# Weight transfers of the first tile regrouped, and Silu in place of sigmoid and product in the paired tiles

## What was changed

In the first tile: the quarters of a set's weights are placed as `(j q n)` instead of `(q j n)` (j is one of the two groups that share a set), so that a store to `combined` has one DMA where it had two, with 2 KB in one piece a partition and group where it had 512 B; casting and subtracting permute on the way. The gated sums' loads and stores are issued by GpSimd. The four wide sets' sums are loaded by SyncE after the first tile, in the space `y_in` that the plain weights leave free, and made by GpSimd in gated groups 1 to 8 of pair 1; their split parts pass through `y_ops`. In the pairs: Silu replaces Sigmoid on ScalarE, the products by the gate go on VectorE (c11) and GpSimd (c12), and the waits on them become waits on the curve. The first and the last tile keep Sigmoid. Semaphores of the squares' steps are merged.

```diff
@@ -131,7 +131,9 @@
     assert GROUPS == 20 and SETS * 2 == GROUPS
-    SET_DMAS = 64
+    SET_DMAS, RAW_DMAS = 32, 64
+    WIDE_SETS = UP2
+    GATED_SETS = GV
     set_place = [("gv", c) for c in range(GV)] + [("up2", c) for c in range(UP2)]
@@ -190,7 +192,8 @@
         with ExitStack() as moved:
-            sb("before_stream", [P, 4, PARTS, TILE], F32, moved)
+            y_in = sb("y_in", [P, 2, PARTS, TILE], F32, moved)
+            sb("x_in", [P, 2, PARTS, TILE], F32, moved)
             stream_in = sb("stream_in", [P, STREAMED, 2 * BLOCK], F32, moved)
...
@@ -422,8 +422,18 @@
-        def half_of(n, r, hi):
-            return weight(blocks[n], hi)[:, r * BLOCK // 2:(r + 1) * BLOCK // 2]
+        def by_quarters(n, ap, order, r):
+            if blocks[n][0] in ("gv", "up2"):
+                ap = ap.rearrange(f"p ({order} n) -> p q j n", q=4, j=2)
+                return ap if r is None else ap[:, 2 * r:2 * r + 2]
+            return ap if r is None else ap[:, r * BLOCK // 2:(r + 1) * BLOCK // 2]
+        def split_to(n, hi, r=None):
+            return by_quarters(n, weight(blocks[n], hi), "j q", r)
+        def split_from(n, r=None):
+            return by_quarters(n, loaded(n), "q j", r)
@@ -436,16 +446,15 @@
                 return streamed(group_base(PAIRS + 1) + f, 1, hi, which * 2 + c)
-            w = weight(("gv", f * P // HALVES), hi).rearrange("p (w k n) -> p w k n", w=2, k=KC)
-            at = f * P % HALVES
-            return w[:, which, c, at:at + P]
+            w = weight(("gv", f // 2), hi).rearrange("p (j q n) -> p j q n", j=2, q=4)
+            return w[:, f % 2, which * 2 + c, :]
...
                 return streamed(group_base(PAIRS + 1) + G + f // 2, 1, hi, f % 2 * 2 + c)
-            w = weight(("up2", f // 4), hi).rearrange("p (e k j n) -> p e k j n", e=2, k=2, j=2)
-            return w[:, f % 4 // 2, c, f % 2, :]
+            w = weight(("up2", f // 4), hi).rearrange("p (j q n) -> p j q n", j=2, q=4)
+            return w[:, f % 2, f % 4 // 2 * 2 + c, :]
@@ -582,21 +591,40 @@
-        def sums_hi(c):
-            return wg0[:, c % 2, 0, :]
-        def sums_lo(c):
-            return wg0[:, c % 2, 1, :]
+        def sums_part(c, h):
+            if c < GV:
+                return wg0[:, c % 2, h, :]
+            return y_ops[:, h, 2 * (c % 2):2 * (c % 2) + 2, :].rearrange("p j m -> p (j m)")
         def sums_raw(c):
-            return stream_in[:, c % 2, BLOCK:]
-        def set_rows(c, j, s, h):
-            return combined[2 * c + j].rearrange("p (s h q n) -> s h p q n", s=2, h=2, q=4)[s, h]
-        def quarters(ap):
-            return ap.rearrange("p (q j n) -> p q j n", q=4, j=2)
+            if c < GV:
+                return stream_in[:, c % 2, BLOCK:]
+            return y_in[:, 1, 2 * (c % 2):2 * (c % 2) + 2, :].rearrange("p j m -> p (j m)")
+        def quarter_of(c, q):
+            if c < GV:
+                w = w_gate if q < 2 else w_value
+                return w[q % 2 * P:(q % 2 + 1) * P, c * HALVES:(c + 1) * HALVES].rearrange("p (j n) -> p j n", j=2)
+            at = (c - GV) * 4 * P + q // 2 * 2 * P
+            return w_up2[q % 2 * P:(q % 2 + 1) * P, at:at + 2 * P].rearrange("p (j n) -> p j n", j=2)
+        def set_rows(c, s, h):
+            return combined[2 * c:2 * c + 2].rearrange("j p (s h m) -> s h p j m", s=2, h=2)[s, h]
+        def store_set(eng, c, s, parts, stored):
+            for h in range(2):
+                eng.dma_start(set_rows(c, s, h),
+                              f32(parts[h]).rearrange("p (j m) -> p j m", j=2)).then_inc(stored, 16)
+        def load_raw(eng, c):
+            raw = sums_raw(c).rearrange("p (j q n) -> p j q n", j=2, q=4)
+            for q in range(4):
+                eng.dma_start(raw[:, :, q, :], quarter_of(c, q)).then_inc(
+                    (raw_loaded if c < GV else raw_wide_loaded)[c % 2], 16)
@@ -637,11 +665,6 @@
-            def store_set(c, s, hi, lo, stored):
-                for h, part in ((0, hi), (1, lo)):
-                    for j in range(2):
-                        sp.dma_start(set_rows(c, j, s, h), quarters(f32(part))[:, :, j, :]).then_inc(stored, 16)
             def store_plain(c):
@@ -651,27 +674,11 @@
                     sp.wait_ge(w_ready, n - EARLY)
-                store_set(c, 1, weight(set_place[c], True), weight(set_place[c], False), plain_stored[c])
-            def load_raw(c):
-                if c < 2:
-                    sp.wait_ge(bank_full, before(0, ("value", 2 * c + 1)) + 1)
-                    sp.wait_ge(plain_stored[c], SET_DMAS)
-                else:
-                    sp.wait_ge(sums_stored[c - 2], SET_DMAS)
-                kind, at = set_place[c]
-                for r, part in enumerate(block_parts(set_place[c])):
-                    dst = sums_raw(c)
-                    if kind == "up2":
-                        dst = dst.rearrange("p (e k n) -> p k e n", e=2, k=KC)[:, r]
-                    else:
-                        dst = dst.rearrange("p (w k n) -> p w k n", w=2, k=KC)[:, r]
-                    sp.dma_start(dst, part).then_inc(raw_loaded[c % 2], 16)
+                store_set(sp, c, 1, [weight(set_place[c], hi) for hi in BOTH], plain_stored[c])
...
                 sp.wait_ge(combined_ready, c + 1)
-                store_set(c, 0, sums_hi(c), sums_lo(c), sums_stored[c])
+                store_set(sp, c, 0, [sums_part(c, h) for h in range(2)], sums_stored[c])
@@ -695,59 +702,54 @@
                 load_block(n)
-            for c in range(GV // 2):
-                store_plain(c)
+            store_plain(0)
             sp.wait_ge(unit_ready, RAW_UNITS)
...
             load_block(7)
-            load_raw(0)
-            load_raw(1)
-            store_sums(0)
+            store_plain(1)
+            store_plain(2)
             load_block(8)
             store_plain(3)
-            load_raw(2)
             load_block(9)
             store_plain(4)
-            store_sums(1)
-            load_raw(3)
-            store_sums(2)
             load_block(10)
             store_plain(5)
-            load_raw(4)
             load_block(11)
-            store_sums(3)
-            load_raw(5)
             load_block(12)
...
             load_block(13)
-            store_sums(4)
-            load_raw(6)
             load_block(14)
             store_plain(7)
-            store_sums(5)
-            load_raw(7)
-            store_sums(6)
-            load_raw(8)
             load_block(15)
             load_block(16)
-            store_sums(7)
-            load_raw(9)
             store_plain(8)
-            store_sums(8)
             store_plain(9)
-            store_sums(9)
+            for c in range(GV, SETS):
+                sp.wait_ge(plain_stored[c], SET_DMAS)
+            sp.wait_ge(bank_full, BANKS)
+            load_raw(sp, GV)
+            load_raw(sp, GV + 1)
             for p in range(1, PAIRS + 1):
...
                     store_tile(0, 0, out_rows, out_turned, 0)
+                    store_sums(GV)
+                    sp.wait_ge(sums_stored[GV], SET_DMAS)
+                    load_raw(sp, GV + 2)
                 else:
...
                     load_v(2 * p + 2, TILE)
+                if p == 1:
+                    store_sums(GV + 1)
+                    sp.wait_ge(sums_stored[GV + 1], SET_DMAS)
+                    load_raw(sp, GV + 3)
+                    store_sums(GV + 2)
+                    store_sums(GV + 3)
             store_pair(PAIRS, 0)
@@ -782,12 +784,12 @@
             pool.wait_ge(early_hi, 1)
-            nc.gpsimd.tensor_tensor(weight(blocks[0], False), w_in[:, 0, :], f32(weight(blocks[0], True)),
+            nc.gpsimd.tensor_tensor(split_to(0, False), split_from(0), f32(split_to(0, True)),
                                     ALU.subtract).then_inc(early_pool, 1)
...
                     pool.wait_ge(early_hi, 2 * n + r)
-                    nc.gpsimd.tensor_tensor(half_of(n, r, False), loaded_half(n, r), f32(half_of(n, r, True)),
+                    nc.gpsimd.tensor_tensor(split_to(n, False, r), split_from(n, r), f32(split_to(n, True, r)),
                                             ALU.subtract).then_inc(early_pool, 1)
@@ -803,29 +805,43 @@
                     pool.wait_ge(h_ready, RAW_UNITS)
-                nc.gpsimd.tensor_tensor(half_of(EARLY, r, False), loaded_half(EARLY, r), f32(half_of(EARLY, r, True)),
+                nc.gpsimd.tensor_tensor(split_to(EARLY, False, r), split_from(EARLY, r), f32(split_to(EARLY, True, r)),
                                         ALU.subtract).then_inc(late_pool, 1)
-            def combine(c):
-                raw = sums_raw(c).rearrange("p (q n) -> p q n", q=4)
-                pool.wait_ge(raw_loaded[c % 2], 32 * (c // 2 + 1))
+            def add_sums(c):
+                raw = sums_raw(c).rearrange("p (j q n) -> p j q n", j=2, q=4)
+                if c < GV:
+                    pool.wait_ge(raw_loaded[c % 2], RAW_DMAS * (c // 2 + 1))
+                else:
```

(102 more changed lines are left out.)

## The computation

```python
def _attn_ref(q, k, v, tau):                  # (1, 6016, 256)
    qn = q / (np.linalg.norm(q, axis=1, keepdims=True) + 1e-06)
    kn = k / (np.linalg.norm(k, axis=1, keepdims=True) + 1e-06)
    s = kn.transpose(0, 2, 1) @ qn / tau      # channels by channels: 256 x 256
    s = s - s.max(-1, keepdims=True)
    a = np.exp(s)
    a /= a.sum(-1, keepdims=True) + 1e-09
    return v @ a

def _moe_ref(x, w_gate, w_val, w_out, rms_g): # 256 -> 1536 -> 256
    rms = np.sqrt(np.mean(x * x, axis=-1, keepdims=True) + 1e-06)
    xn = x / rms * rms_g
    g = xn @ w_gate
    silu = g * (1.0 / (1.0 + np.exp(-g)))
    return silu * (xn @ w_val) @ w_out

def _moe2_ref(x, w_in, w_out):                # 256 -> 2048 -> 256
    h = x @ w_in
    g = h - np.tanh(h)
    return g @ w_out
```

## Baseline

| what | value |
|---|---|
| median of 3 runs | 1235.88 us (1227.99 to 1237.10) |
| profiled execution: time, span in the trace | 1230.14 us, 1228.3 us |
| TensorE matmul, weight load | busy 1148.6 us (94%), 916.0 us (75%) |
| VectorE, ScalarE, GpSimd | 972.1 us (79%), 637.1 us (52%), 700.9 us (57%) |
| DMA | 176.14 MB in 168194 packets, 149168 of them under 2 KB |
| product by the gate, VectorE L1844 (c11, and the wide groups' subtraction) | 100 of 686 ns |
| products of c12, GpSimd L852 and L854 | 55 of 1302 ns and 55 of 1628 ns |
| sums of weights, GpSimd L816, L818, L820 | 40 of 924 ns, 10 of 1283 ns, 10 of 2610 ns |
| ACT_TABLE_LOAD | 1283 ns each |

### Its profile

The page is one execution under the profiler, slowest core; times in us unless marked ns, Lnnn a source line. Parts: engine busy times, 40 slices in busy tenths (PEclk is TensorE's granted clock), DMA queues, the critical chain, the costliest instruction groups (busy, mean ns, idle before and its releaser), DMA issues.

```text
span 1228.3 us, 15565 instructions
## 1 busy us (share of the span) xinstructions
PE 1148.6 (94%) x5018; PEld 916.0 (75%) x5018; DVE 972.1 (79%) x1345; ACT 637.1 (52%) x1081; POOL 700.9 (57%) x563
## 2 busy tenths in 40 slices
PE   9993968999999999898999998999999999899999
PEld 8872746887776887676888676787777788677898
DVE  6893767887888888888888787888787888877766
ACT  7852533455664445565444655444665444565322
POOL 4755674673575675566576357577357566356410
PEclk9997979999999999999999999999999999999999
DMA  9849888452224553223653222654232454232462
GB/s 374 268 118 274 265 234 229 144 157 78 100 98 122 164 156 108 103 71 113 165 157 140 74 103 69 173 158 141 78 103 94 117 162 142 92 128 83 125 170 83
DMA packets 168194, 176.14 MB, mean 143 GB/s; under 512 B 92720, under 2 KB 149168, under 8 KB 155312
## 3 DMA queue, kind: packets, MB, share of 16 engines
q0 software_dynamic: 17280, 115.35, 27.9%
q1 hardware_dynamic: 150400, 59.27, 18.5%
q10 hardware_dynamic: 432, 0.52, 0.1%
HBM read 147.98 MB, written 27.13 MB: 143 GB/s over the span
## 4 chain that ended last, share of the span: by engine, by line
PE 60%; DVE 16%; POOL 6%; issue 6%; ACT 6%; SPq 3%; DMA 3%; ACTq 0%; DVEq 0%; POOLq 0%
PE ring L2000 27%; PE y_acc L1982 10%; PE out_acc L1982 10%; PE ring L2084 4%; DVE h_lo L1688 3%; PE y_acc L1913 2%; SPq L643 2%; POOL w_in L873 2%; DVE w_in L1704 2%; DVE x_ops L1605 2%; PE y_acc L2118 1%; PE ring L2016 1%; POOL h_lo L858 1%; DVE w_in L1714 1%; DMA combined<-wg 1%
## 5 line engine op out<-in xcount | busy, mean ns | idle before, releaser
L2000 PE MATMUL ring<-x_ops,stream 128*128 128x512 f32 x1260 | 308.9, 391 | 3.6 <-DVE act L1844 2.2
L1688 DVE TENSOR_TENSOR h_lo<-act,h_hi 128x512 fp32r<-128x512 f32 x240 | 237.7, 990 | 85.6 <-ACT h_hi L1139 84.7
L2000 PEld LDWEIGHTS ring<-x_ops,stream 128*128 128x128 f32 x1260 | 236.1, 188 | 57.7 <-DVE act L1844 3.9
L1125 ACT ACTIVATE act<-w_in 128x512 f32<-128x512 f32 x180 | 112.5, 633 | 244.7 <-DVE w_in L1714 123.8
L2000 PE MATMUL ring<-y_ops,stream 128*128 128x512 f32 x840 | 216.3, 398 | 15.6 <-DVE y_ops L1739 11.6
L1139 ACT CAST h_hi<-act 128x512 fp32r<-128x512 f32 x280 | 169.9, 621 | 101.6 <-POOL act L854 52.4
L873 POOL TENSOR_TENSOR w_in<-w_in 128x512 f32<-128x512 f32 x100 | 141.0, 1410 | 137.1 <-DVE w_in L1699 137.1
L1982 PE MATMUL y_acc<-h_hi,wd 128*128 128x512 f32 x560 | 199.6, 403 | 6.6 <-DVE h_lo L1688 5.9
L2000 PEld LDWEIGHTS ring<-y_ops,stream 128*128 128x128 f32 x840 | 154.9, 189 | 65.7 <-issue 21.3
L1982 PE MATMUL out_acc<-h_hi,wd 128*128 128x512 f32 x560 | 191.7, 392 | 12.0 <-POOL h_lo L858 10.4
L1982 PEld LDWEIGHTS y_acc<-h_hi,wd 128*128 128x128 f32 x560 | 105.0, 187 | 51.4 <-DVE h_lo L1688 29.3
(11 more groups left out here) (285 smaller groups left out, 1948.3 us busy)
## 6 DMA issues: line engine op xcount, KB each, us to landing
stream<-combined POOLq DMA_DIRECT2D x100, 1024.0 KB, 5.1
combined<-wg SPq DMA_DIRECT2D x64, 256.0 KB, 4.6
stream<-combined POOLq DMA_DIRECT2D x20, 512.0 KB, 4.5
qk_in<-in_k_dram SPq DMA_DIRECT2D x9, 512.0 KB, 8.9
qk_in<-in_q_dram SPq DMA_DIRECT2D x9, 512.0 KB, 9.8
v_in<-in_v_dram SPq DMA_DIRECT2D x72, 64.0 KB, 2.3
combined<-wu SPq DMA_DIRECT2D x16, 256.0 KB, 4.9
w_in<-in_moe_w_out_dram SPq DMA_DIRECT2D x12, 256.0 KB, 4.5
```

The source lines that it names most:

```text
L1125: nc.scalar.activation(act[:, curve_slot(i, k), :], src, func).then_inc(curve_ready[k], 1)
L1688: nc.vector.tensor_tensor(h_lo[:, slot, :], act[:, curve_slot(i, k), :], f32(h_hi[:, slot, :]), ALU.subtract).then_inc(unit_lo[k], 1)
L2000: ins = nc.tensor.matmul(part_bank(i, part), streamed(group_base(p) + i, s, w_part, at), made[:, 0 if x_part else 1, OPERAND[part], :], st ...
```

## Measured

New time over old: 1.0061, so slower.

The changed kernel takes 1240.27 us in the median of 13 runs (1238.34 to 1242.04), the kernel before, run beside it, 1233.83 us (1227.12 to 1237.80). The ratio is 1.0061, with a 95% interval of 1.0044 to 1.0077: slower by 0.6%. I had forecast 1207 us, in a range of 1190 to 1224.

A forecast was written before the change was run, and what follows sets the result against it. TensorE was taken to bound the kernel nearly everywhere except the first tile after 95 us, where VectorE would become the limit. The sum was 1235.9 - 23 - 6 + 1 = 1207.9, stated as 1207 us, range 1190 to 1224.

The forecast's parts named there:

- Block loads arrive early and TensorE's idling in the first tile shrinks: First tile after 95 us: less queued ahead of block loads, so some 18 of TensorE's 37.5 us idle go.
- VectorE becomes the limit of the first tile, so 23 us are kept: First tile: VectorE, busy 20.4 + 34.0 then 34.8 us, limits the gain to 23 us, idling and clock together.
- GpSimd's own queue: First group of pair 1: held back by GpSimd's in-order loads and stores; with more table loads, first tile gains nothing.
- 1243 us for both: Strongest opposing case: extra function-table loads in every pair plus GpSimd's queue delaying pair 1; slower overall was given 0.06.
- The higher clock: First tile: a higher granted clock saves about 5 us more of the 24.8 + 32.1 us of matmuls.
- The products by the gate go and the pairs win up to 6 us: All five pairs: without these VectorE and GpSimd products, at most 9.6 us of TensorE's waits go, 6 counted.
- two waits that the 6 us were taken from: All five pairs: TensorE's waits of 5.9 and 3.7 us on the gate products' chains, at most 9.6 us.
- Pair 1 pays 1 us for the wide sums: Pair 1: about 30 us of GpSimd work spread over eight gated groups with 1.3 us more room each; 1 us charged.
- More table loads with Silu beside Tanh, the other danger: Every pair: if Silu and Tanh share no function table, more loads of 1.28 us inside ScalarE's chain.

The follow-up runs named there:

- v_moved: The changed kernel with GpSimd's split of V one place later, ahead of the next group's c22 sum; 1228.24 us, 0.9965 of the kernel before.
- v_halves: The changed kernel with GpSimd's split of V cut into two instructions at the same place; 1244.16 us, 1.0094 of the kernel before.
- scratch2: The changed kernel with `dynamic_dma_scratch_size` 2048 in place of 1024, nothing else; 1225.06 us, 0.9944 of the kernel before.

## Looking back

### Why the prediction was wrong

The forecast was 1207 us: 23 us won in the first tile, 6 us in the pairs, 1 us lost in pair 1. It measured 1240.3 us against 1233.8, and the main cause is GpSimd. Its chain of loads, sums and stores holds back pair 1, so that TensorE idles 22.8 us, and in the pairs VectorE's product beside its long instructions now takes up to 3.22 us in place of 0.68. Measured between the streaming loads that GpSimd issues in each pair's first group, the first tile came out 15.7 us short of the forecast, pair 1 12.2 us, and pairs 2 to 5 9.8 us, if all 6 us of the pairs are put there.

**Block loads arrive early and TensorE's idling in the first tile shrinks: right, and more than forecast.** TensorE ended the first tile at 166.3 us of the span, against 198.4 before, 32 us earlier. Which part of it is owed to the longer pieces of the stores and which to the transfers that left SyncE's queue was not run separately.

**VectorE becomes the limit of the first tile, so 23 us are kept: wrong, and the largest step.** VectorE did become the limit of the tile's own work (busy 39.3 of 45 us from 95 to 140 us, and 20.0 of 20 us after that). But the end of the stretch was set by GpSimd, which had no term in the sum. TensorE stood idle 22.8 us for the first streamed group of pair 1, which GpSimd can only request once it has made and stored all six gated sums, and pair 1 began only 7.3 us earlier than before. GpSimd took up to 20.6 us for a set, with seven idle waits of 2.2 to 6.1 us in front of its loads, 26.3 us in all; the first streaming load went out at 182.5 us. With nothing changed but `dynamic_dma_scratch_size`, 2048 in place of 1024, these waits vanished, that load went out at 164.4 us, the idling fell to 2.8 us, and the kernel took 1225.1 us, 0.9944 of the time before. The same value in the kernel before changed nothing (0.9991). The forecast did name GpSimd's own queue, each load and store waited for in order, as a danger, but only together with one of ScalarE's function tables (1243 us for both), and it never added up GpSimd's chain of the six sets to see when it would end. That 1243 lies near the measured 1240.3 is luck: the tables were loaded no more often than before, and the rest of the loss came from the pairs.

**The higher clock: right up to 160 us, then given back.** The granted clock was 1.00 from 95 to 140 us where it had been 0.77, and 1.00 up to 160 us. It was 0.72 in the tile's last 6 us and 0.50 when TensorE went on after the idling.

**The products by the gate go and the pairs win up to 6 us: wrong in sign.** With Silu alone in the kernel before, pairs 2 to 4 were 1.2 to 1.9 us longer each, and the kernel took 1.0036 of the time before. TensorE's waits on VectorE's low parts were taken as waits for the length of the chain. What lengthened the pairs are two groups of each, in which GpSimd splits V (a subtraction of 2.41 us). There VectorE's product of two SBUF operands now came due 1.0 us after GpSimd had begun the split, and took 3.2 us in place of 0.7. In the kernel before it came due 1.9 us after the start of the split, with the removed product ahead of it, and took 1.1 us; GpSimd idled 0.3 us behind the split. With the split moved to where GpSimd idles, Silu alone took 0.9941 of the time before, and the five pairs together were 5.7 us shorter. That this is near the 6 us counted is partly luck: of the two waits that the 6 us were taken from, one fell from 5.9 to 3.6 us and the other stayed at 3.7.

**Pair 1 pays 1 us for the wide sums: mis-sized, it came out 13 us longer.** GpSimd's room was counted as a sum over the group, and there was enough. What cost was where the work stood: 7.6 us in one group, for weights that SyncE requested behind a wait for something else (with SyncE's order changed pair 1 took 198.2 us in place of 203.9), and 1.4 to 2.2 us in each of three groups in which GpSimd's long subtraction stood (2.4 us and more), one of them with the split of V as well; in the first two VectorE's product took 2.8 and 2.7 us in place of 0.7, and in the third what was late stays open.

**More table loads with Silu beside Tanh, the other danger: not so.** ScalarE's trace has 16 ACT_TABLE_LOAD, 1283 ns each, before and after.

With all four causes mended in one kernel (`dynamic_dma_scratch_size`, the place of the split of V, SyncE's order in pair 1, the place of the wide sums' low parts) the change gives 1202.2 us, 0.974 of the time before; the forecast of 1207 was 0.977 of the 1235.9 us that it started from. Pair 1 then begins 23.1 us earlier than before, and the five pairs together are 6.4 us shorter. So the gains that were counted on are there to be had; what was missed is that the change puts loads, sums and a tight place of the order on one engine.

### What to carry to other kernels

When transfers move from one engine's queue to another's, follow the new owner's whole chain (issue, waits between its own issues, work, store) up to the first thing that others need from it; here TensorE was done with the first tile 32 us earlier and then idled 22.8 us for GpSimd's chain. When an instruction is taken out, look at what now runs side by side: a short VectorE product of two SBUF operands that fell behind GpSimd's long instruction and the next one took 3.2 us here in place of 0.7. Look for another place for the long one: with GpSimd's split put where GpSimd had idled (449.58 us in v_moved, 2.85 us), VectorE's product ahead of it took 0.68 us, and beside it a sum with one operand in PSUM 0.67 us and a low part with both in SBUF 1.41 us. And measure the halves of a change singly before giving one up: here each half alone was slower (1.0036 and 1.0027 of the time before). With the split of V moved, the Silu half alone came to 0.9941, and both halves with all causes mended to 0.9740.

### What the runs showed of the hardware

VectorE against GpSimd: a VectorE product of 128 x 512 with both operands in SBUF took 0.68 us with GpSimd idle (v_moved, 447.49 us) and up to 3.22 us beside GpSimd's instructions on SBUF in the changed kernel, while sums with one operand in PSUM took 0.68 us beside a GpSimd subtraction of 2.41 us (before, 442.45 and 443.05 us). Over three GpSimd instructions standing back to back (1.31, 1.31 and 1.30 us in v_halves), VectorE got in at neither change, and its product took 3.36 us. At other changes without a gap it did get in: in pair 1 of the changed kernel the products at 213.16 and 245.08 us, each beside a subtraction of 2.39 us, ended 0.56 and 0.54 us after it, and GpSimd's next instructions, which had begun by then, took 1.71 us in place of 1.30 and 2.80 in place of 2.41. Where GpSimd idled 0.3 us behind its subtraction (before, from 444.17 us), VectorE got in there too, and its product ended at 444.73, 0.56 us after the subtraction.

GpSimd's loads: in the changed kernel, with `dynamic_dma_scratch_size` at 1024, the fourth of four loads of 128 partitions by 2 x 512 B went out after an idling of 3.1 to 6.1 us in each of the six sets; at 2048 (scratch2) it went out at once in all six.

TensorE's clock at the start of pair 1: the last matmul of the first tile and the first fifteen of pair 1 in the changed kernel, the latter in scratch2, and both in the kernel before:

```profile
165.74 0.57 PE L2146 MATMUL out_acc<-h_hi,wd 128*128 128x512 f32 x1
189.14 5.67 PE L2027 MATMUL ring<-x_ops,stream 128*128 128x512 f32 x15 [22.83 <-issue]
```

```profile
172.90 5.27 PE L2027 MATMUL ring<-x_ops,stream 128*128 128x512 f32 x15 [2.76 <-issue]
```

```profile
197.74 0.63 PE L2118 MATMUL out_acc<-h_hi,wd 128*128 128x512 f32 x1
198.16 3.89 PE L2000 MATMUL ring<-x_ops,stream 128*128 128x512 f32 x15
```

With no pause ahead of them the fifteen matmuls took 3.89 us, at a granted clock of 0.80 from 198 to 200 us and 1.00 after. After 22.8 us of idling they took 5.67 us, at 0.50 up to 193 us and 0.90 in the next 2 us. After 2.8 us of idling they took nearly as long, 5.27 us, at 0.50 from 173 to 176 us and 0.90 in the next 2 us. So in these two runs the fifteen matmuls took 1.4 and 1.8 us longer than without a pause, on top of the idling, and 20 us more of idling made 0.40 us of the difference.
